# Attention and two MLPs in one kernel: in each layer's second product, the passes alternate between the two output halves

## The chip, the core and the metric

The kernel runs on one core of one Trainium2 chip. The core has a matrix engine (TensorE, "PE" in the profile; its weight loads are listed apart as "PEld"), VectorE ("DVE"), ScalarE ("ACT"), GpSimd ("POOL") and SyncE ("SP", which only issues DMAs here). They run side by side and wait for one another by semaphores. Matrix products are written into PSUM, which has 8 banks of 512 fp32 columns for each of 128 partitions; everything else lies in SBUF. The metric is the device time of one execution in microseconds, as the median of three runs; a separate, profiled execution gives the rows.

## What is computed

An attention over the channels (256 x 256 scores from 6016 tokens), and then two MLP layers of 256 -> 2048 -> 256 on the 6016 tokens, in fp32:

```python
qn = q / (np.linalg.norm(q, axis=1, keepdims=True) + 1e-06)
kn = k / (np.linalg.norm(k, axis=1, keepdims=True) + 1e-06)
s = kn.transpose(0, 2, 1) @ qn / tau
a = np.exp(s - s.max(-1, keepdims=True))
a /= a.sum(-1, keepdims=True) + 1e-09
x = (v @ a).reshape(6016, 256)
h = x @ w_in                                   # layer A
y1 = (h * np.clip(h + 3.0, 0.0, 6.0) / 6.0) @ w_out
h = y1 @ w2_in                                 # layer C
r = np.maximum(h, 0.0)
out = (r * r) @ w2_out
```

## The kernel before

The first 63 us compute the scores, the softmax, and the product of the attention matrix with the first weights (`aw`), so that layer A starts from `v`. The rest, some 1060 us, is the two MLP layers, and the change lies there.

**Three passes.** Every operand is split in two fp32r parts, a high and a low one (`aw_hi`, `aw_lo`, `g_hi`, `g_lo` and so on). A product is made of three matmuls that add into the same PSUM bank: high weights by high operand (line 366), high weights by low operand (line 367), low weights by high operand (line 368). One such matmul is called a pass here. Each has its own weight load of 128 x 128, and streams 502 columns, one token each.

**Tiles and steps.** The tokens stand in 12 blocks of 502 (`TB`), the 2048 hidden channels in 16 tiles of 128 (`HT`). With two layers there are 2 x 16 x 12 = 384 hidden tiles (`NT`), numbered t. TensorE goes through them in 384 steps: step t runs `make(t + 4)` and then `use(t)`. `make` is the first product of a layer for a later tile: six passes (two input tiles of 128 channels, three passes each), all into one of four PSUM banks, `H0 + f % 4`. `use` is the second product for tile t: it adds the tile's contribution to the 256 output channels, which stand in two halves of 128, each with a bank of its own (`Y1`, `Y1 + 1` for layer A, `Y2`, `Y2 + 1` for layer C). It too has six passes, three for each half m. The banks of `use` collect over the 16 tiles of a block and layer. Layers A and C alternate by blocks in a loop of 32 steps that runs ten times, with steps written out before and behind it.

**The other engines.** For each tile ScalarE reads the bank of the first product and writes `u` (line 508), VectorE multiplies it into the activation g (lines 631 and 634), ScalarE rounds that to `g_hi` (line 518), VectorE computes `g_lo` (line 549). `u`, `g_hi` and `g_lo` have four buffers each, taken by t modulo 4. `use(t)` waits, ahead of all its passes, for the semaphore `g_split`, which says that both parts of g are there. Its last pass raises `g_used`, on which the buffers of g and the copies of the output banks wait. The order on every engine is that in which the instructions are written.

**The end.** In the very last tile the last pass of the first half also raises `first_half_done`. ScalarE then copies the first half out of PSUM (line 535) and SyncE stores it (line 288); VectorE copies the second half after the last `g_used` (line 659) and SyncE stores that (line 290).

Of the kernel before, what the change touches and what calls it, by code (L numbers as in the profile page):

```python
# [26 lines left out]
P = 128  # L27
# [6 lines left out]
TB = 502  # L34
# [6 lines left out]
GB = 4  # L41
# [5 lines left out]
def attention_mlp_mlp(nc: bass.Bass, q: bass.AP, k: bass.AP, v: bass.AP, tau: bass.AP, w_in: bass.AP,  # L47
# [5 lines left out]
    CT = C // P  # L53
    HT = F // P
    NBLK = out.shape[0]
    NT = 2 * HT * NBLK
# [8 lines left out]
    def tile_at(t):  # L65
        if t < LOOP0:
            return "A", t // HT, t % HT
        if t < TAIL0:
            turn, p = divmod(t - LOOP0, PER)
            return ("C", turn, p) if p < HT else ("A", turn + 2, p - HT)  # L70
        p = t - TAIL0
        return "C", NBLK - 2 + p // HT, p % HT

    def at(n, i, per=PER):

        return n if i is None else n + i * per

    with ExitStack() as ctx:
# [3 lines left out]
        def sem(name):  # L82
            return ctx.enter_context(nc.semaphore(name))
# [39 lines left out]
        g_hi = in_tiles("g_hi", [P, GB, TB], F32R, 0)  # L123
        g_lo = in_tiles("g_lo", [P, GB, TB], F32R, GBYTES)
# [19 lines left out]
        ps = ctx.enter_context(nc.psum_tensor("ps", [P, 8, 512], F32))  # L144
# [43 lines left out]
        first_half_done = sem("first_half_done")  # L188
# [55 lines left out]
        def y2_bank(blk):  # L244

            return Y1 if blk == NBLK - 1 else Y2
# [70 lines left out]
        def aw_piece(n):  # L317

            pair, odd = n // 4 * 2, n % 4
            return (pair + odd % 2) * 512, odd // 2  # L320
# [5 lines left out]
        def _(pe):  # L326
# [9 lines left out]
            for c, n in enumerate(QK_CHUNKS):  # L336
                pe.wait_ge(qk_in[c], 32)
                for r in range(r0, r0 + n):
                    if r == SUMS_AT:
# [3 lines left out]
                        for m in range(CT):  # L343
                            last = nc.tensor.matmul(ps[:, QS, C + m:C + m + 1], acc[:, 0, 1, m * P:(m + 1) * P],
                                                    ones[:, 0:1], start=True, stop=True)
                        last.then_inc(sums_done, 1)
                    for m in range(CT):
                        last = nc.tensor.matmul(ps[:, SC + m, 0:C], k_sb[:, r, m * P:(m + 1) * P], q_sb[:, r, :],  # L348
                                                start=(r == 0), stop=(r == RG - 1))
# [7 lines left out]
            for m in range(CT):  # L357
                pe.wait_ge(exp_done, m + 1)
                for j in range(CT):
                    last = nc.tensor.transpose(ps[:, TR + m, j * P:(j + 1) * P],  # L360
                                               s_sb[:, m, j * P:(j + 1) * P], ident[:, :])
                last.then_inc(tr_done, 1)

            def three_passes(dst, w_hi, w_lo, x_hi, x_lo, first, final):

                nc.tensor.matmul(dst, w_hi, x_hi, start=first, stop=False)  # L366
                nc.tensor.matmul(dst, w_hi, x_lo, start=False, stop=False)  # L367
                return nc.tensor.matmul(dst, w_lo, x_hi, start=False, stop=final)  # L368


            for n in range(NAW):
                c0, m = aw_piece(n)
# [3 lines left out]
                for j in range(CT):  # L376
                    last = three_passes(ps[:, (AW0 + n) % 8, :], aT_hi[:, m, j, :], aT_lo[:, m, j, :],
                                        wi_hi[:, j, c0:c0 + 512], wi_lo[:, j, c0:c0 + 512], j == 0, j == CT - 1)
# [26 lines left out]
            def use(t, i):  # L405

                kind, blk, ht = tile_at(t)
                pe.wait_ge(g_split, at(t + 1, i))
                if t == 0:
                    pe.wait_ge(w_split, WOUT_PIECES)  # L410
                    pe.wait_ge(aw_split, NAW)
                if kind == "A" and ht == 0 and blk > 0:
                    pe.wait_ge(y1_split, at(blk, i, 1))
                if kind == "C" and ht == 0 and t == TAIL0 + HT:
                    pe.wait_ge(y1_split, NBLK)
                elif kind == "C" and ht == 0:
                    pe.wait_ge(y2_copied, at(blk + 1, i, 1))
                hi, lo = (wo_hi, wo_lo) if kind == "A" else (w2o_hi, w2o_lo)
                bank = Y1 if kind == "A" else y2_bank(blk if i is None else 0)
                for m in range(CT):  # L420
                    cols = slice(m * P, (m + 1) * P)
                    last = three_passes(ps[:, bank + m, 0:TB], hi[:, ht, cols], lo[:, ht, cols],
                                        g_hi[:, t % GB, :], g_lo[:, t % GB, :], ht == 0, ht == HT - 1)
                    if t == NT - 1 and m == 0:
                        last.then_inc(first_half_done, 1)
                last.then_inc(g_used, 1)

            def step(t, i=None):
                if t + LAG < NT:
                    make(t + LAG, i)  # L430
                if t >= 0:
                    use(t, i)
# [255 lines left out]
```

## Time and profile before

| what | value |
|---|---|
| device time, median of 3 runs | 1127.64 us (1125.78 to 1127.75) |
| span of the profiled execution | 1124.0 us |
| TensorE matmul busy | 1114.9 us (99%) |
| TensorE weight load busy | 921.3 us (82%) |
| VectorE, ScalarE busy | 578.0 us (51%), 505.7 us (45%) |
| share of the chain of waits on TensorE | 98% |

The span goes from the first to the last instruction of the one execution that was profiled; what lies around it is not in the profile. The busy time of TensorE counts passes that overlap their successors as they are drawn, so a busy TensorE is not one at its peak. The chain of waits is followed back from the last instruction, at each step to what released it; its pieces in order of time give the distance from one pass to the next.

### The profile page before, as it was taken

How to read it: one execution, taken by the hardware profiler on the slowest of the kernel's cores; microseconds unless marked ns; L12 is line 12 of the kernel's file. 1: busy time of each engine (PE TensorE's matmuls, PEld its weight loads, DVE VectorE, ACT ScalarE, POOL GpSimd, SP SyncE). 2: the span in 40 equal slices, each digit the busy share in tenths (PEclk: the TensorE clock that was granted, in tenths of full speed). 3: DMA queues.
4: the chain of work that ended last, by engine and by line, in shares of the span. 5: the costliest groups of instructions: out<-in, count | busy, mean ns of one | idle time of the engine just before them, and what ended most of it. 6: DMA issues, size and time to landing. Idle time of an engine off the chain costs nothing.

```text
span 1124.0 us, 13582 instructions
## 1 busy us (share of the span) xinstructions
PE 1114.9 (99%) x4882; PEld 921.3 (82%) x4882; DVE 578.0 (51%) x846; ACT 505.7 (45%) x865; POOL 0.8 (0%) x7
## 2 busy tenths in 40 slices
PE   8999999999999999999999999999999999999998
PEld 7888788888888888888888888888888888888887
DVE  6886445454454444544545445544445445454443
ACT  6675444444443444434444444444444444443443
POOL 0000000000000000000000000000000000000000
PEclk9999999999999999999999999999999999999999
DMA  9641000100100100100000010010010010000000
GB/s 359 249 150 38 1 1 1 37 0 0 37 0 0 37 0 0 37 0 0 13 23 0 0 37 0 0 37 0 0 37 0 0 37 0 0 18 1 0 19 19
DMA packets 13393, 33.28 MB, mean 30 GB/s; under 512 B 1216, under 2 KB 5568, under 8 KB 13376
## 3 DMA queue, kind: packets, MB, share of 16 engines
q1 hardware_dynamic: 13376, 33.05, 8.3%
q8 instruction: 11, 0.18, 0.1%
q14 instruction: 6, 0.05, 0.0%
HBM read 26.88 MB, written 6.17 MB: 29 GB/s over the span
## 4 chain that ended last, share of the span: by engine, by line
PE 98%; DVE 1%; DMA 1%; ACT 0%; SPq 0%; issue 0%
PE ps L368 32%; PE ps L366 32%; PE ps L367 32%; PE ps L348 3%; DMA k_sb<-in_k 1%; DVE norms L579 0%; DVE y_lo L610 0%; ACT y_hi L481 0%; DVE s_sb L584 0%; DVE top L587 0%; SPq L257 0%; DVE v_raw L659 0%; ACT s_sb L467 0%; DVE aT_lo L549 0%; PE ps L342 0%
## 5 line engine op out<-in xcount | busy, mean ns | idle before, releaser
L508 ACT ACTIVATE u<-ps 128x502 f32<-128x502 f32 x384 | 226.6, 590 | 589.1 <-PE ps L368 589.1
L634 DVE SCALAR_TENSOR_TENSOR u<-ps,u 128x502 f32<-128x502 f32 x192 | 130.7, 681 | 267.5 <-ACT u L508 267.4
L549 DVE TENSOR_TENSOR g_lo<-u,g_hi 128x502 fp32r<-128x502 f32 x384 | 258.8, 674 | 8.2 <-ACT g_hi L518 8.2
L631 DVE SCALAR_TENSOR_TENSOR u<-u,ps 128x502 f32<-128x502 f32 x192 | 130.1, 678 | 240.8 <-ACT u L508 240.0
L518 ACT ACTIVATE g_hi<-u 128x502 fp32r<-128x502 f32 x384 | 236.7, 616 | 0.3 <-PE ps L368 0.3
L368 PE MATMUL ps<-g_hi,w2o_lo 128*128 128x502 f32 x384 | 152.0, 396 | 0.0
L368 PE MATMUL ps<-g_hi,wo_lo 128*128 128x502 f32 x384 | 151.5, 394 | 0.0
L366 PE MATMUL ps<-g_hi,wo_hi 128*128 128x502 f32 x384 | 149.7, 390 | 1.0 <-DVE y_lo L610 1.0
L366 PE MATMUL ps<-v_hi,aw_hi 128*128 128x502 f32 x384 | 150.7, 392 | 0.0
L368 PE MATMUL ps<-v_hi,aw_lo 128*128 128x502 f32 x384 | 150.5, 392 | 0.0
L367 PE MATMUL ps<-g_lo,w2o_hi 128*128 128x502 f32 x384 | 150.4, 392 | 0.0
L367 PE MATMUL ps<-v_lo,aw_hi 128*128 128x502 f32 x384 | 150.3, 391 | 0.0
L366 PE MATMUL ps<-g_hi,w2o_hi 128*128 128x502 f32 x384 | 150.2, 391 | 0.0
L367 PE MATMUL ps<-g_lo,wo_hi 128*128 128x502 f32 x384 | 150.0, 391 | 0.0
L366 PE MATMUL ps<-y_hi,w2i_hi 128*128 128x502 f32 x352 | 138.0, 392 | 0.0
L368 PE MATMUL ps<-y_hi,w2i_lo 128*128 128x502 f32 x352 | 137.1, 389 | 0.0
L367 PE MATMUL ps<-y_lo,w2i_hi 128*128 128x502 f32 x352 | 137.0, 389 | 0.0
L367 PEld LDWEIGHTS ps<-v_lo,aw_hi 128*128 128x128 f32 x384 | 73.2, 191 | 15.6
L366 PEld LDWEIGHTS ps<-g_hi,wo_hi 128*128 128x128 f32 x384 | 72.4, 188 | 16.6 <-issue 1.5
L367 PEld LDWEIGHTS ps<-g_lo,w2o_hi 128*128 128x128 f32 x384 | 72.6, 189 | 16.1
L366 PEld LDWEIGHTS ps<-v_hi,aw_hi 128*128 128x128 f32 x384 | 72.8, 189 | 15.4
L367 PEld LDWEIGHTS ps<-g_lo,wo_hi 128*128 128x128 f32 x384 | 72.4, 189 | 15.8
(79 smaller groups left out, 845.4 us busy)
## 6 DMA issues: line engine op xcount, KB each, us to landing
v_raw<-in_v SPq DMA_DIRECT2D x12, 502.0 KB, 3.7
out_y<-y_sb SPq DMA_DIRECT2D x11, 502.0 KB, 3.3
q_sb<-in_q SPq DMA_DIRECT2D x10, 512.0 KB, 11.4
k_sb<-in_k SPq DMA_DIRECT2D x10, 512.0 KB, 12.5
w_raw<-in_w_out SPq DMA_DIRECT2D x8, 512.0 KB, 6.4
wi_raw<-in_w_in SPq DMA_DIRECT2D x4, 512.0 KB, 13.3
w_raw<-in_w_in SPq DMA_DIRECT2D x4, 512.0 KB, 4.3
q_sb<-in_q SPq DMA_DIRECT2D x2, 256.0 KB, 8.8
```

The costliest lines, as they stand in the source:

```text
L348: last = nc.tensor.matmul(ps[:, SC + m, 0:C], k_sb[:, r, m * P:(m + 1) * P], q_sb[:, r, :], start=(r == 0), stop=(r == RG - 1))
L366: nc.tensor.matmul(dst, w_hi, x_hi, start=first, stop=False)
L367: nc.tensor.matmul(dst, w_hi, x_lo, start=False, stop=False)
L368: return nc.tensor.matmul(dst, w_lo, x_hi, start=False, stop=final)
L508: nc.scalar.activation(u[:, f % UB, :], ps[:, H0 + f % HB, 0:TB], ACT.Relu, bias=3.0 if kind == "A" else 0.0).then_inc(u_ready, 1)
L518: nc.scalar.activation(g_hi[:, t % GB, :], u[:, t % UB, :], ACT.Copy).then_inc(g_hi_ready, 1)
L549: return nc.vector.tensor_tensor(out_, in_, hi.bitcast(F32), ALU.subtract)
L631: ins = nc.vector.scalar_tensor_tensor(out=u[:, f % UB, :], in0=u[:, f % UB, :], scalar=6.0, in1=h, op0=ALU.min, op1=ALU.mult)
L634: ins = nc.vector.scalar_tensor_tensor(out=u[:, f % UB, :], in0=h, scalar=0.0, in1=u[:, f % UB, :], op0=ALU.max, op1=ALU.mult)
```

## The change

Only `use` is changed. Its six matmuls stay the same, and each bank gets its three passes in the same order as before, but the loop over the passes is now the outer one and the loop over the halves the inner one.

```diff
-                for m in range(CT):
-                    cols = slice(m * P, (m + 1) * P)
-                    last = three_passes(ps[:, bank + m, 0:TB], hi[:, ht, cols], lo[:, ht, cols],
-                                        g_hi[:, t % GB, :], g_lo[:, t % GB, :], ht == 0, ht == HT - 1)
-                    if t == NT - 1 and m == 0:
-                        last.then_inc(first_half_done, 1)
+                x_hi, x_lo = g_hi[:, t % GB, :], g_lo[:, t % GB, :]
+                for n, (w, x) in enumerate(((hi, x_hi), (hi, x_lo), (lo, x_hi))):
+                    for m in range(CT):
+                        last = nc.tensor.matmul(ps[:, bank + m, 0:TB], w[:, ht, m * P:(m + 1) * P], x,
+                                                start=(ht == 0 and n == 0), stop=(ht == HT - 1 and n == 2))
+                        if t == NT - 1 and n == 2 and m == 0:
+                            last.then_inc(first_half_done, 1)
                 last.then_inc(g_used, 1)
```

What TensorE's instructions are in a row, before, in a step of the loop that belongs to layer C (`ps` is PSUM, `y_hi` and `y_lo` are the two parts of the block, `w2i` and `w2o` the weights of the layer's first and second product; a row is one pass, with its line, its weights behind the comma, and the semaphores that it waits for):

```order
L368 MATMUL ps<-y_hi,w2i_lo 128x502
L366 MATMUL ps<-g_hi,w2o_hi 128x502 [waits g_split]
L367 MATMUL ps<-g_lo,w2o_hi 128x502
L368 MATMUL ps<-g_hi,w2o_lo 128x502
L366 MATMUL ps<-g_hi,w2o_hi 128x502
L367 MATMUL ps<-g_lo,w2o_hi 128x502
L368 MATMUL ps<-g_hi,w2o_lo 128x502
L385 REGISTER_ALU
L366 MATMUL ps<-y_hi,w2i_hi 128x502 [waits g_ready]
```

The first three rows of the second product go into the first half's bank, the next three into the second half's. The same place after, where "x2" stands for two rows that read alike, one for each half:

```order
L368 MATMUL ps<-y_hi,w2i_lo 128x502
L423 MATMUL ps<-g_hi,w2o_hi 128x502 [waits g_split]
L423 MATMUL ps<-g_hi,w2o_hi 128x502
L423 MATMUL ps<-g_lo,w2o_hi 128x502 x2
L423 MATMUL ps<-g_hi,w2o_lo 128x502 x2
L385 REGISTER_ALU
L366 MATMUL ps<-y_hi,w2i_hi 128x502 [waits g_ready]
```

The six passes stand between the same neighbours and behind the same wait, all on line 423; each operand of g is now read twice in a row, once for each half.

The end of TensorE's program, before, with the last tile's six passes:

```order
L368 MATMUL ps<-g_hi,w2o_lo 128x502
L366 MATMUL ps<-g_hi,w2o_hi 128x502 [waits g_split]
L367 MATMUL ps<-g_lo,w2o_hi 128x502
L368 MATMUL ps<-g_hi,w2o_lo 128x502
L366 MATMUL ps<-g_hi,w2o_hi 128x502
L367 MATMUL ps<-g_lo,w2o_hi 128x502
L368 MATMUL ps<-g_hi,w2o_lo 128x502
L78 UNCONDITIONAL_BRANCH
```

And the same end after:

```order
L423 MATMUL ps<-g_hi,w2o_lo 128x502 x2
L423 MATMUL ps<-g_hi,w2o_hi 128x502 [waits g_split]
L423 MATMUL ps<-g_hi,w2o_hi 128x502
L423 MATMUL ps<-g_lo,w2o_hi 128x502 x2
L423 MATMUL ps<-g_hi,w2o_lo 128x502 x2
L78 UNCONDITIONAL_BRANCH
```

The last pass of the first half, which raises `first_half_done`, was the third of the six and is now the fifth.

## Rows read from the trace of the kernel before

**Rows 1.** The page: busy time of TensorE, and its granted clock in 40 slices.
```profile
PE 1114.9 (99%) x4882; PEld 921.3 (82%) x4882; DVE 578.0 (51%) x846; ACT 505.7 (45%) x865; POOL 0.8 (0%) x7
...
PEclk9999999999999999999999999999999999999999
```

**Rows 2.** The page: the chain of waits by engine and by line.
```profile
PE 98%; DVE 1%; DMA 1%; ACT 0%; SPq 0%; issue 0%
PE ps L368 32%; PE ps L366 32%; PE ps L367 32%; PE ps L348 3%; DMA k_sb<-in_k 1%; DVE norms L579 0%; DVE y_lo L610 0%; ACT y_hi L481 0%; DVE s_sb L584 0%; DVE top L587 0%; SPq L257 0%; DVE v_raw L659 0%; ACT s_sb L467 0%; DVE aT_lo L549 0%; PE ps L342 0%
```

**Rows 3.** The chain in order of time: start us, length us, what.
```profile
70.98 0.26 PE ps L368
...
512.16 0.26 PE ps L368
...
523.17 0.26 PE ps L368
...
1106.69 0.26 PE ps L368
```

**Rows 4.** Passes by line and shape: xcount | busy us, mean ns of one | idle.
```profile
L368 PE MATMUL ps<-g_hi,w2o_lo 128*128 128x502 f32 x384 | 152.0, 396 | 0.0
L368 PE MATMUL ps<-g_hi,wo_lo 128*128 128x502 f32 x384 | 151.5, 394 | 0.0
...
L368 PE MATMUL ps<-v_hi,aw_lo 128*128 128x502 f32 x384 | 150.5, 392 | 0.0
L367 PE MATMUL ps<-g_lo,w2o_hi 128*128 128x502 f32 x384 | 150.4, 392 | 0.0
L367 PE MATMUL ps<-v_lo,aw_hi 128*128 128x502 f32 x384 | 150.3, 391 | 0.0
L366 PE MATMUL ps<-g_hi,w2o_hi 128*128 128x502 f32 x384 | 150.2, 391 | 0.0
L367 PE MATMUL ps<-g_lo,wo_hi 128*128 128x502 f32 x384 | 150.0, 391 | 0.0
L366 PE MATMUL ps<-g_hi,wo_hi 128*128 128x502 f32 x384 | 149.7, 390 | 1.0 <-DVE y_lo L610 1.0
...
L368 PE MATMUL ps<-y_hi,w2i_lo 128*128 128x502 f32 x352 | 137.1, 389 | 0.0
L367 PE MATMUL ps<-y_lo,w2i_hi 128*128 128x502 f32 x352 | 137.0, 389 | 0.0
```

**Rows 5.** TensorE in order of time, one second product: start us, length us, what.
```profile
522.77 0.39 PE L367 MATMUL ps<-g_lo,w2o_hi 128*128 128x502 f32 x1
523.00 0.42 PE L368 MATMUL ps<-g_hi,w2o_lo 128*128 128x502 f32 x1
523.26 0.40 PE L366 MATMUL ps<-g_hi,w2o_hi 128*128 128x502 f32 x1
523.49 0.39 PE L367 MATMUL ps<-g_lo,w2o_hi 128*128 128x502 f32 x1
523.72 0.42 PE L368 MATMUL ps<-g_hi,w2o_lo 128*128 128x502 f32 x1
523.98 0.40 PE L366 MATMUL ps<-y_hi,w2i_hi 128*128 128x502 f32 x1
```

**Rows 6.** Weight loads of the second product by line and shape, as rows 4.
```profile
L367 PEld LDWEIGHTS ps<-g_lo,w2o_hi 128*128 128x128 f32 x384 | 72.6, 189 | 16.1
...
L366 PEld LDWEIGHTS ps<-g_hi,w2o_hi 128*128 128x128 f32 x384 | 72.4, 189 | 15.3
```

**Rows 7.** All engines in order of time, the tail: columns as rows 5.
```profile
1119.96 0.59 ACT L535 ACTIVATE v_raw<-ps 128x502 f32<-128x502 f32 x1 [4.10 <-PE ps L368]
...
1120.58 0.34 SPq L288 DMA_DIRECT2D out_y<-v_raw  x1
1120.64 0.68 DVE L659 COPY v_raw<-ps 128x502 f32<-128x502 f32 x1 [4.06 <-PE ps L368]
1121.35 0.33 SPq L290 DMA_DIRECT2D out_y<-v_raw  x1
```

## The prediction

> **What bounds the kernel now.** I read the page first: TensorE is busy for 1114.9 us of the 1124.0 us span, and its granted clock stands at 9 tenths or more in every slice [rows 1]. A busy TensorE need not be the bound, so the chain of waits comes next: 98% of the span is TensorE, 32% on each of the lines 366 to 368, which are the three passes of a product [rows 2]. No other engine has more than 1%. So the time is the number of passes times the distance from one to the next, and no wait of another engine has to be removed or can be put in the way cheaply. The distance is read from the chain in order of time: from 512.16 to 523.17 us four steps of 12 passes run, 11.01 us or 229 ns a pass [rows 3]. In all there are 4608 such passes (384 steps of 12), 2304 of them in the second products: 2304 x 229 ns = 528 us is what the change touches.
>
> The groups by shape tell whether a bank's succession costs anything inside those 229 ns [rows 4]. Each pass in the profile is drawn longer than the distance (it overlaps its successor), but a larger mean there means a later successor. In the second product, lines 366 and 367 are always followed by a pass into the same bank: 391, 390, 392 and 391 ns. Line 368 is always followed by a pass into another bank: 396 and 394 ns. In the first product, line 367 is followed by the same bank (391 and 389 ns) and line 368 by another bank in one of two cases (392 and 389 ns). So adding twice in a row into a bank shows no price at all; if anything, the switch does.
>
> The step drawn out in time says where those 4 ns come from [rows 5]: at 523.00 and 523.72 us line 368 takes 0.42 us and the next pass starts 0.26 us later, where the other passes stand 0.23 us apart. In the chain there are 142 such pieces of 0.26 us, 129 of line 368 and 13 of line 366, the first at 70.98 and the last at 1106.69 us [rows 3]; nearly all lie in steps that use the first of the four g buffers. They recur every fourth step (512.16 and 523.17 us, 11.01 us apart), so they are no chance events: they go with the buffer and with what ScalarE and VectorE do at that moment. 142 x (0.26 - 0.23) us = 4.3 us is all that they cost.
>
> **The change part by part.** Nothing is added or removed: 2304 passes, as many weight loads, the same semaphores. ScalarE, VectorE and SyncE get the same instructions. Four things move.
>
> First, the banks. In each of 384 second products four successions into the same bank (two in each half) turn into switches: 1536 in all, and all six passes of the product are now followed by a switch. What a switch costs is bounded by rows: 395 - 391 = 4 ns if line 368 of the second product is typical of switches, that is 1536 x 4 ns = +6.1 us; and about 0 by line 368 of the first product, which is within 1 ns of line 367 though half of its passes are followed by a switch [rows 4]. Below nothing, it is bounded by the best group: if the same-bank passes at 391 ns came down to the 389 ns seen, 1536 x 2 ns = -3.1 us. I take 0: the first product is the cleaner case, since its passes have the same shape and its switches do not fall on the long pieces, which are what lifts the 396 and 394 ns: 129 x 30 ns over 768 passes is 5 ns each.
>
> The Trainium skill, TensorE: Matmul & The Clock Gate (section Back-to-back issue gap), gives a formula by which 502 columns would follow each other after an estimated 212 ns, 17 ns less than the 229 ns here. If the bank were what holds the passes apart, the page's figure would make the change worth an estimated 1536 x 17 ns = 26 us. The rows of the first product disagree: five of its six successions stay in one bank, and they are as long as the rest.
>
> Second, the weights. Before, passes one and two of a half load the same weights twice in a row; now no two loads in a row are the same. A repeated load is not cheaper: 189 ns for the repeat (line 367), 189 ns for the new one (line 366) [rows 6]. It hides behind a pass of 229 ns either way, with 40 ns to spare. I take 0.
>
> Third, the order in which the moving operand is read: high, low, high, high, low, high becomes high, high, low, low, high, high. No wait hangs on it, since the wait for the low part stands ahead of all six passes. What it can do is move the long pieces. The ones at the sixth pass of a product keep their place, operand and successor; those at the third pass now read the low part instead of the high one. If all go, -4.3 us; if every one of the four new switches in the 96 steps on the first buffer becomes long, 384 x 30 ns = +11.5 us. I take 0, because the long pieces follow the buffer and the moment, and neither changes.
>
> Fourth, the tail. In the last product the first half is finished by the fifth pass instead of the third, two passes or 0.46 us later. ScalarE's copy then starts at 1120.42 instead of 1119.96 us, its 0.59 us end at 1121.01, and SyncE issues the first store at about 1121.04 instead of 1120.58, for 0.34 us, to 1121.38. VectorE's copy ends at 1121.32 as before, so the second store goes out at about 1121.39 instead of 1121.35 us [rows 7]. That is +0.04 us, and up to +0.4 us if the two stores, now nearer to each other, slow one another by all of the lost lead. I take +0.1 us. Inside the loops nothing else waits for a half: the copies of both banks wait for the sixth pass, which stays last.
>
> **The sum.** 1124.0 + 0 + 0 + 0 + 0.1 = 1124.1 us of span. The span of the profiled execution is 3.6 us under the median of the unprofiled runs, 1127.64 us (1125.78 to 1127.75), by what lies around the span; the forecast is therefore 1127.7 us. A measurement of this kernel can tell about 0.2%, or 2.3 us, from no change.
>
> **The rivals.** *A switch of banks has a price.* It ends slower: 1536 switches x 4 ns, with the tail, 1133.8 us; if instead the long pieces spread over the new switches, 1139. For it: 129 of 142 long pieces stand just ahead of a switch. Against it: the change from the first product to the second is a switch too, in every step, and has no such piece in the chain. It is slower from 1.5 ns a switch on (1536 x 1.5 ns = 2.3 us).
>
> *The long pieces go away.* -4.3 us, so 1123.5 us; for it, their dependence on what is read at one moment; against it, that 82 of the 129, counted by their place in the step, are the sixth pass of a product (as the one at 523.72 us [rows 5]), which the change leaves as it is.
>
> *Adding into one bank twice in a row has a small price.* -3.1 us, so 1124.6 us, faster than the forecast by 0.3%. Against it: lines 366 and 367, with the same bank behind them, have the shorter means.
>
> *The clock falls.* TensorE would be granted 1.2 instead of 2.4 GHz for some of the passes. If one in fifty of the 528 us ran at half the clock, +10.6 us: 1138 us. Against it: the clock never fell [rows 1], with a switch at least twice in every step, and idle time between passes is not created. The Trainium skill, TensorE: Matmul & The Clock Gate (section A second HAM failure mode: psum-queue depth-cycling), tells of a kernel that cycled through banks and lost clock by it, which speaks against the change; the trace does not bear that out, as the first products already run in four banks by turns.
>
> **How the numbers follow.** Forecast, within 0.2% of before, time 1127.7 us with a range of its own from 1125.4 to 1130.0: 0.62. A switch has a price, or the long pieces spread, slower by over 0.2%: 0.19. The clock falls: 0.02. The long pieces go away: 0.12. The same bank has a price: 0.05. So faster 0.17, within 0.2% 0.62, slower 0.21. The range reaches down to the end of the long pieces, 1123.5 us, and up to the 4 ns a switch, 1133.8 us, rounded in to 1133.5; beyond it lie the clock, the spread of the long pieces to all new switches, and what was not thought of, less than 2 in 10.
>
> **What would show it.** In the profile of the changed kernel the second product has one line for its six passes. If its six groups (two for each weight and operand) stay at 390 to 396 ns and the chain shows some 100 to 180 pieces of 0.26 us, the forecast's steps hold. If all six rise to 394 ns or more, the switch has a price. If the pieces of 0.26 us at the sixth pass disappear too, they hung on the order and not on buffer and moment. If a slice of the granted clock falls, it is the clock. In the tail, the copy on ScalarE should start two passes later and the second store not more than 0.1 us later, measured from the last pass. The prediction is wrong if four steps no longer take 10.98 to 11.03 us: 25 ns more or less in each of the 96 fours is 2.4 us.

## The result: 0.55% faster, and the profile after

The changed kernel takes 1120.49 us (median; 1120.08 to 1120.93) against 1126.88 us before, a ratio of 0.9945 with a 95% interval from 0.9932 to 0.9958. That is faster, where no change was forecast, and it lies below both ranges of the prediction: the forecast's own, from 1125.4 us, and the whole one, from 1123.5 us.

The page of the changed kernel has the same limit as [rows 1, 2]: TensorE is busy for 99% of the span, its granted clock stands at 9 tenths or more in every slice, and the chain of waits is 98% TensorE. The second product is now line 423.

```profile
span 1118.9 us, 13582 instructions
...
PE 1110.2 (99%) x4882; PEld 919.5 (82%) x4882; DVE 578.0 (52%) x846; ACT 506.1 (45%) x865; POOL 0.8 (0%) x7
...
PEclk9999999999999999999999999999999999999999
...
PE 98%; DVE 1%; DMA 1%; ACT 0%; SPq 0%; issue 0%
```

The span is 5.1 us shorter. From the start of the first pass of layer A to the start of the last pass of all, it was 1056.71 us before and is 1051.45 us after: 5.26 us, a little more than the span lost. The front is 0.2 us shorter and the tail 0.4 us longer. So the passes themselves stand closer. The groups by shape (count, busy us, mean ns, idle), to be held against [rows 4]:

```profile
L368 PE MATMUL ps<-v_hi,aw_lo 128*128 128x502 f32 x384 | 149.9, 390 | 0.0
...
L368 PE MATMUL ps<-y_hi,w2i_lo 128*128 128x502 f32 x352 | 136.8, 389 | 0.0
L423 PE MATMUL ps<-g_hi,wo_hi 128*128 128x502 f32 x384 | 119.1, 391 | 1.0 <-DVE y_lo L611 1.0
L423 PE MATMUL ps<-g_hi,w2o_hi 128*128 128x502 f32 x384 | 118.7, 390 | 0.0
L423 PE MATMUL ps<-g_hi,w2o_lo 128*128 128x502 f32 x384 | 118.5, 390 | 0.0
L423 PE MATMUL ps<-g_hi,wo_lo 128*128 128x502 f32 x384 | 118.3, 389 | 0.0
L423 PE MATMUL ps<-g_lo,wo_hi 128*128 128x502 f32 x384 | 118.0, 388 | 0.0
L423 PE MATMUL ps<-g_lo,w2o_hi 128*128 128x502 f32 x384 | 118.0, 389 | 0.0
```

The two groups of low weights fell from 396 and 394 ns to 390 and 389 ns. The high weights by low g fell by 3 ns. (The busy time in these groups shrinks for another reason: two passes of one group now overlap.) In the chain in order of time a second product can now be one piece of six passes:

```profile
509.25 1.37 PE ps L423 x6
...
520.14 1.37 PE ps L423 x6
...
547.46 1.40 PE ps L423 x6
550.22 1.34 PE ps L423 x6
...
558.44 1.40 PE ps L423 x6
```

The four steps that took 11.01 us before [rows 3] take 10.89 us (509.25 to 520.14), but the four from 547.46 to 558.44 us take 10.98 us, where the same four took 11.02 us. So a change made alike in every step did not pay alike. Counted from the starts of the passes over all steps, what tells them apart is not the layer of the second product but the place from which the first product of the same step, just ahead of it, reads its block. In the 176 steps where that is `y1_hi` and `y1_lo`, a step went from 2.752 to 2.725 us on average, 4.7 us in all. In the other 204, where it is a buffer of v (`v_hi` and `v_lo` also hold the last block of y1), all that was gained is 0.5 us.

Counted in the same way, 143 passes of the second product stood 0.25 us or more ahead of their successor before, and 49 do after, all on the first place of a product. Of these, 48 lie in steps on the third g buffer (the pieces of 1.40 us), and in each the first product just ahead reads a buffer of v. The loss of 94 such passes accounts for some 2.5 of the 5.3 us; the rest is ordinary passes, 0.9 ns shorter on average in the second product and 0.3 ns in the first.

### The profile page after: what moved, and what is told of

Read it like the earlier page. It is cut to its first block, busy times and chain, and to the rows that moved or that the text cites. A ratio compares the mean times of both kernels' runs of the same rounds, so it can differ in the third digit from the quotient of the medians.

```text
span 1118.9 us, 13582 instructions
## 1 busy us (share of the span) xinstructions
PE 1110.2 (99%) x4882; PEld 919.5 (82%) x4882; DVE 578.0 (52%) x846; ACT 506.1 (45%) x865; POOL 0.8 (0%) x7
## 4 chain that ended last, share of the span: by engine, by line
PE 98%; DVE 1%; DMA 1%; ACT 0%; SPq 0%; issue 0%
PE ps L423 47%; PE ps L366 16%; PE ps L367 16%; PE ps L368 16%; PE ps L348 3%; DMA k_sb<-in_k 1%; DVE norms L580 0%; DVE y_lo L611 0%; ACT y_hi L482 0%; DVE s_sb L585 0%; DVE top L588 0%; SPq L257 0%; DVE v_raw L660 0%; ACT s_sb L468 0%; DVE aT_lo L550 0%
## 5 line engine op out<-in xcount | busy, mean ns | idle before, releaser
L423 PE MATMUL ps<-g_hi,wo_hi 128*128 128x502 f32 x384 | 119.1, 391 | 1.0 <-DVE y_lo L611 1.0
L423 PE MATMUL ps<-g_hi,w2o_hi 128*128 128x502 f32 x384 | 118.7, 390 | 0.0
L423 PE MATMUL ps<-g_hi,w2o_lo 128*128 128x502 f32 x384 | 118.5, 390 | 0.0
L423 PE MATMUL ps<-g_hi,wo_lo 128*128 128x502 f32 x384 | 118.3, 389 | 0.0
L423 PE MATMUL ps<-g_lo,wo_hi 128*128 128x502 f32 x384 | 118.0, 388 | 0.0
L423 PE MATMUL ps<-g_lo,w2o_hi 128*128 128x502 f32 x384 | 118.0, 389 | 0.0
L368 PEld LDWEIGHTS ps<-v_hi,aw_lo 128*128 128x128 f32 x384 | 72.7, 189 | 15.7
```

The source lines that it names most:

```text
L423: last = nc.tensor.matmul(ps[:, bank + m, 0:TB], w[:, ht, m * P:(m + 1) * P], x, start=(ht == 0 and n == 0), stop=(ht == HT - 1 and n == 2))
```

## The experiments

The kernel before was timed again beside each group of runs; its medians there lie between 1126.0 and 1127.9 us. "MLP stretch" means, as above, from the first pass of layer A to the last pass of all in the profiled execution. Ahead of it lies the front, which took from 62.9 to 66.2 us in the profiled executions, whatever the kernel, so the stretch tells kernels apart better than the medians do. The runs are numbered e1 to e17 in the order of the expectations below. In some of these kernels the line numbers are a few higher than before.

### Banks or operands: the two parts of the change taken apart

The change does two things at once: the banks alternate, and the parts of g are read as high, high, low, low, high, high instead of high, low, high, high, low, high. Two kernels do one of them each (`passes` lists half, weights, operand):

```diff
 # e1: banks alternate, g read in the old order
+ passes = ((0, hi, x_hi), (1, hi, x_lo), (0, lo, x_hi), (1, hi, x_hi), (0, hi, x_lo), (1, lo, x_hi))
 # e2: one half after the other, g read in the new order
+ passes = ((0, hi, x_hi), (0, lo, x_hi), (0, hi, x_lo), (1, hi, x_lo), (1, hi, x_hi), (1, lo, x_hi))
```

> The second product alternates between the two banks as in the changed kernel, but reads g in the old order: high, low, high, high, low, high (half 0 high weights by high g, half 1 high weights by low g, half 0 low by high, half 1 high by high, half 0 high by low, half 1 low by high). If the succession in one bank was what cost (theory B), this is as fast as the changed kernel: ratio 0.994 to 0.996, second product 1364 ns a step. If the order in which g is read is what matters (theory O), it is as slow as before: ratio 0.999 to 1.001, 1377 ns, long passes of 0.255 us on third and sixth place in steps on the first g buffer. If every rearrangement draws a new set of coincidences between TensorE's reads and the other engines (theory C), the long passes stand in other places or are fewer, and the ratio lies anywhere from 0.993 to 1.003.

Measured (e1): 1128.01 us, ratio 1.001 (1.0001 to 1.002). The MLP stretch is 1056.70 us, that of the kernel before to 10 ns; in the profiled execution the front (65.8 us) and the tail (4.1 us) are longer. TensorE in order of time (start us, length us, what), the step that answers to [rows 5]:

```profile
524.79 0.39 PE L425 MATMUL ps<-g_hi,w2o_hi 128*128 128x502 f32 x1
525.02 0.39 PE L425 MATMUL ps<-g_lo,w2o_hi 128*128 128x502 f32 x1
525.25 0.42 PE L425 MATMUL ps<-g_hi,w2o_lo 128*128 128x502 f32 x1
525.51 0.40 PE L425 MATMUL ps<-g_hi,w2o_hi 128*128 128x502 f32 x1
525.74 0.39 PE L425 MATMUL ps<-g_lo,w2o_hi 128*128 128x502 f32 x1
525.97 0.42 PE L425 MATMUL ps<-g_hi,w2o_lo 128*128 128x502 f32 x1
526.23 0.40 PE L366 MATMUL ps<-y_hi,w2i_hi 128*128 128x502 f32 x1
```

Although every pass here goes to the other bank than the one ahead, and the halves of the weights come in another order, the lengths are those of before, with the long passes at the third and sixth place.

> The halves stay one after the other, three passes into one bank and three into the other as before, but g is read in the order of the changed kernel: high, high, low, low, high, high (half 0: high weights by high g, low by high, high by low; half 1: high by low, high by high, low by high). Theory B: as before, ratio 0.999 to 1.001. Theory O: as the changed kernel, ratio 0.994 to 0.996, no long pass in the second product. Theory C: anywhere from 0.993 to 1.003, with long passes at places of its own.

Measured (e2): 1120.52 us, ratio 0.9955 (0.9942 to 0.9969); MLP stretch 1051.39 us against 1051.45 us in the changed kernel. The same step (1.37 us from 520.07 to 521.44 where it was 1.43, and no long pass):

```profile
520.07 0.39 PE L425 MATMUL ps<-g_hi,w2o_hi 128*128 128x502 f32 x1
520.30 0.39 PE L425 MATMUL ps<-g_hi,w2o_lo 128*128 128x502 f32 x1
520.52 0.62 PE L425 MATMUL ps<-g_lo,w2o_hi 128*128 128x502 f32 x2
520.98 0.39 PE L425 MATMUL ps<-g_hi,w2o_hi 128*128 128x502 f32 x1
521.21 0.39 PE L425 MATMUL ps<-g_hi,w2o_lo 128*128 128x502 f32 x1
521.44 0.39 PE L366 MATMUL ps<-y_hi,w2i_hi 128*128 128x502 f32 x1
```

Three passes in a row into one bank, and the full gain. The alternation of the banks, which is what the change is about, is worth nothing inside the MLP stretch. The order in which the streamed operand is read is worth all of it; the order of the weights, which differs from before in e1 and from the changed kernel in e2, nothing.

### The other engines made quiet

> The kernel before, with the elementwise work on u and g (ScalarE's two and VectorE's two instructions per tile) cut to 8 of 502 columns from tile 32 on; this part of the computation is left out, and TensorE keeps all its passes. Theory B: the 0.255 us passes stay, since TensorE's order is the same: four steps still take 11.01 us. Theory O, if it needs only TensorE's own reads: they stay too. Theory C: without the other engines' reads and writes they go, four steps take 10.9 us or less, and all six places of the second product have the same mean.

```diff
- nc.scalar.activation(g_hi[:, t % GB, :], u[:, t % UB, :], ACT.Copy)
+ nc.scalar.activation(g_hi[:, t % GB, 0:cut(t)], u[:, t % UB, 0:cut(t)], ACT.Copy)   # cut: 8 from t = 32 on
```

(One of four instructions is shown; the other three are cut in the same way.) Measured (e3): one run, 1125.76 us, with the span of before to 0.1 us. ScalarE and VectorE are busy 19% and 20% instead of 45% and 51%, and the long passes are where they were; in order of time:

```profile
522.83 0.20 ACT L521 ACTIVATE g_hi<-u 128x8 fp32r<-128x8 f32 x1
522.97 0.17 DVE L637 SCALAR_TENSOR_TENSOR u<-ps,u 128x8 f32<-128x8 f32 x1 [2.45 <-ACT u L511]
523.02 0.42 PE L371 MATMUL ps<-g_hi,w2o_lo 128*128 128x502 f32 x1
...
523.07 0.17 DVE L552 TENSOR_TENSOR g_lo<-u,g_hi 128x8 fp32r<-128x8 f32 x1
523.27 0.40 PE L369 MATMUL ps<-g_hi,w2o_hi 128*128 128x502 f32 x1
...
523.74 0.42 PE L371 MATMUL ps<-g_hi,w2o_lo 128*128 128x502 f32 x1
```

The second long pass, at 523.74 us, has no other engine's work beside it at all. In the whole trace 142 of the 143 long passes of the second product are left. So they are no meeting with ScalarE or VectorE. Theory C, which was also the one in the prediction, falls.

> The changed kernel with the same cut: elementwise work on u and g on 8 of 502 columns from tile 32 on, that part of the computation left out. Theory B: it stays about 5 us under the quiet kernel before. Theory C: it equals the quiet kernel before within 1.5 us, since what told them apart was the meeting with the other engines.

Measured (e4): 1120.71 us in one run, span 1118.9 us, that of the changed kernel. The 5 us stay without the other engines.

### The first product in the new order

> The second product as before; in the first product the six passes read the block in the order high, high, low of the first input tile and low, high, high of the second, all into one bank as before. Theory R (a pass that reads the same operand as the one ahead saves time, whatever the operand is): the first product gains as the second did, ratio 0.994 to 0.996, about 13 ns a step there. Theory A (the gaps follow from the SBUF addresses that successive passes read, so each operand order draws a pattern of its own): the ratio is anywhere from 0.993 to 1.005, and layers A and C, whose blocks lie at other addresses, move by different amounts.

> The changed kernel, with the first product reading in the new order too (high, high, low; low, high, high). Theory R: the two gains add up, ratio 0.988 to 0.991. Theory A: the gains do not add up; anywhere from 0.990 to 1.003.

The edit, in the first product, where all six passes add into one bank (input tile, weights, operand):

```diff
+ passes = ((0, hi, x_hi), (0, lo, x_hi), (0, hi, x_lo), (1, hi, x_lo), (1, hi, x_hi), (1, lo, x_hi))
```

Measured: with the first product alone (e5) 1120.68 us, ratio 0.9954 (0.9940 to 0.9968); with both (e6) 1120.68 us, ratio 0.9955 (0.9941 to 0.9969). Each order alone gains 0.5%, and the two do not add up, so a repeated operand does not save a fixed time. The number of e5 came out in the band of theory R, but not by its mechanism. Its first products became 1.1 us shorter in all, and its second products, whose order is that of the kernel before, 4.6 us. The step of [rows 5] had two long passes and has none here:

```profile
520.47 0.38 PE L368 MATMUL ps<-g_hi,w2o_lo 128*128 128x502 f32 x1
520.70 0.39 PE L366 MATMUL ps<-g_hi,w2o_hi 128*128 128x502 f32 x1
...
521.15 0.39 PE L368 MATMUL ps<-g_hi,w2o_lo 128*128 128x502 f32 x1
521.38 0.39 PE L402 MATMUL ps<-y_hi,w2i_hi 128*128 128x502 f32 x1
```

So what is read in the first product ahead changes the passes of the second. Both runs speak against R.

### The addresses of g

Each row of g has 502 columns, 2008 bytes. By the layout that the kernel's text gives, the four buffers of `g_hi` start 192, 152, 112 and 72 bytes above a multiple of 512 bytes from the weights (2008 is 40 short of 2048), those of `g_lo` 32, 504, 464 and 424. Two kernels give each buffer 512 columns, so that all of g starts alike:

```diff
-        g_hi = in_tiles("g_hi", [P, GB, TB], F32R, 0)
+        g_hi = in_tiles("g_hi", [P, GB, 512], F32R, 0)[:, :, 0:TB]      # g_lo and u likewise
```

> The kernel before, with the buffers of u and g 2048 bytes apart instead of 2008 (512 columns allotted, 502 used); no instruction changes its place. Theory R: nothing changes, ratio 0.999 to 1.001. Theory A: the four buffers of g start at like addresses, so steps on them no longer differ: the spread of the second product over the four buffers (1346 to 1434 ns before) falls under 20 ns, and the time moves.

> The changed kernel with the same padding of u and g. Theory R: ratio 0.994 to 0.996 as without padding. Theory A: its distance to the padded kernel before need not be 0.5%; it may vanish or turn.

Measured: the old order (e7) 1116.90 us, ratio 0.9918 (0.9901 to 0.9934); the new order (e8) 1117.44 us, ratio 0.9922 (0.9905 to 0.9939). The MLP stretch is 1048.191 and 1048.186 us, equal to 5 ns. With the addresses of g alike, the order of its two parts is worth nothing, and the padding alone gives more than the change did. Behind first products that read from the same place, the four buffers now have the same second product to within 1 ns (but for one step with a wait, early in layer A).

> The kernel before, with u and g 96 bytes higher in SBUF and nothing else changed (stride 2008 as before). If the gaps follow from the addresses that successive passes read (theory A), the passes of the second product get other lengths though no instruction changes its place: long passes on other buffers or none, ratio anywhere from 0.990 to 1.004. If only the difference in address within g matters, and not where g lies to the blocks, the second product keeps its 1377 ns and its long passes, ratio 0.999 to 1.001.

> The changed kernel with the same shift of 96 bytes. Theory A: its time moves too, and its distance to the shifted kernel before is not the 0.55% of the unshifted pair, of either sign. If the order of reads saved by itself: again 0.4 to 0.7% under the shifted kernel before.

The edit adds 96 bytes to the three offsets and changes nothing else. Measured: the old order (e9) 1119.65 us, ratio 0.9945 (0.9929 to 0.9962); the new order (e10) 1121.10 us, ratio 0.9958 (0.9944 to 0.9973). Moving g by 96 bytes gives the kernel before as much as the change gave, and after that the new order brings nothing; the MLP stretch is 1050.97 and 1051.58 us. The step of [rows 5] in the old order, with g moved, has no pass of 0.26 us:

```profile
519.88 0.39 PE L368 MATMUL ps<-g_hi,w2o_lo 128*128 128x502 f32 x1
520.11 0.39 PE L366 MATMUL ps<-g_hi,w2o_hi 128*128 128x502 f32 x1
...
520.57 0.39 PE L368 MATMUL ps<-g_hi,w2o_lo 128*128 128x502 f32 x1
520.80 0.38 PE L366 MATMUL ps<-y_hi,w2i_hi 128*128 128x502 f32 x1
```

### All streamed rows alike

> The kernel before with u, g and all blocks of both layers' inputs (v, y1) in rows of 512 columns, so that every operand that TensorE streams in the two layers starts at a multiple of 2048 bytes from the others; a weight tile of the attention moves to make room. Theory A: all 12 passes of a step take about 227 ns, as the second product did with g alone padded; 2720 ns a step in both layers against 2730 on average there, about 1113 us. If like addresses are good only within g: the first product stays at 1354 to 1376 ns, about 1117 us.

> The changed kernel with the same layout. Theory A: with all starting addresses alike the order of operands has nothing left to change: within 0.1% of the kernel before in that layout. Otherwise it differs by 0.2% or more.

The edit pads `v_hi`, `v_lo`, `y1_hi`, `y1_lo` and the first block in the same way; all then start a whole number of 512 bytes from each other and from the weights. Measured: 1100.22 us in the old order (e11), ratio 0.9767 (0.9751 to 0.9783), and 1099.88 us in the new one (e12), ratio 0.9767 (0.9751 to 0.9783). The MLP stretch is 1030.229 us in both. A step, from the first pass of one to that of the next (old order):

```profile
511.86 0.39 PE L366 MATMUL ps<-y_hi,w2i_hi 128*128 128x502 f32 x1
...
514.54 0.39 PE L366 MATMUL ps<-y_hi,w2i_hi 128*128 128x502 f32 x1
...
517.22 0.39 PE L366 MATMUL ps<-y_hi,w2i_hi 128*128 128x502 f32 x1
```

Every step takes 2.68 us, or 223.3 ns a pass on average, in both layers (apart from two waits early in layer A); before it was 11.01 / 4 = 2.75 us. This was better than the 1113 us that theory A expected, and it beats both kernels of the case by far more than the change did.

### What the addresses have to be alike to

With all rows alike, one question is whether that alone counts. The next kernels move all streamed rows together and leave the weights where they are (an unused tensor of 32, 64 or 128 bytes is placed ahead of them):

> The kernel before with all streamed operands in rows of 512 columns (as in the all-padded run), and all of them 32 bytes higher, so that their starts leave 32 bytes over a multiple of 128. Theory A1 (what counts is where a row starts against a multiple of 128 bytes): about as slow as 64 over, 2720 ns a step, ratio 0.986 to 0.992. Theory A2 (what counts is only that all rows start alike): 2680 ns a step, ratio 0.975 to 0.979.

> The same, 64 bytes higher. In the kernel before with g alone padded, g started 64 bytes over a multiple of 128 and its passes took 226.7 ns; with all padded, on multiples of 128, 223.3 ns. Theory A1: 226.7 ns a pass, 2720 ns a step, ratio 0.988 to 0.992. Theory A2: 2680 ns, ratio 0.975 to 0.979.

> The same, 128 bytes higher: again on multiples of 128. Theories A1 and A2 both: 2680 ns a step, ratio 0.975 to 0.979. If it is slower, multiples of 256 are what counts.

Measured: 1121.65 us at 32 bytes (e13; ratio 0.9958, 0.9943 to 0.9972), 1114.78 us at 64 (e14; 0.9898, 0.9881 to 0.9914) and 1116.70 us at 128 (e15; 0.9915, 0.9898 to 0.9931). The MLP stretch is 1051.69, 1045.58 and 1045.57 us. A step of the run at 64 bytes, from the fourth pass of a second product to that of the next, takes 2.72 us:

```profile
513.03 0.39 PE L367 MATMUL ps<-g_hi,w2o_hi 128*128 128x502 f32 x1
...
515.75 0.39 PE L367 MATMUL ps<-g_hi,w2o_hi 128*128 128x502 f32 x1
```

At 128 bytes it is 2.72 us on average (2.714 and 2.725 by turns, from tile to tile), at 32 bytes 2.74 us. Alike among themselves is not enough, so A2 falls; and multiples of 128 are not good in themselves, so A1 falls too. But the shift had also moved the streamed rows against the weights. The last two kernels place the unused tensor ahead of everything, so that weights and rows move together:

> The all-padded kernel before, with everything in SBUF 128 bytes higher, the weights too (in the run just before, the streamed operands alone were 128 bytes higher, and a step took 2720 ns). Theory D (what counts is how the starts of the streamed rows lie to those of the weights): 2680 ns a step as in the all-padded kernel, ratio 0.975 to 0.979. Theory S (what counts is where a streamed row itself starts): 2720 ns, ratio 0.988 to 0.993.

> The same with 64 bytes in place of 128. Theory D: 2680 ns a step, ratio 0.975 to 0.979. Theory S: 2720 ns, as with the streamed operands alone 64 bytes higher, ratio 0.988 to 0.992.

Measured: 1099.44 us at 128 bytes (e16), ratio 0.9750 (0.9733 to 0.9766), and 1100.58 us at 64 (e17), ratio 0.9758 (0.9742 to 0.9775). The MLP stretch is 1030.236 us in both, against 1030.229 us in e11. The step is 2.68 us again, here with 128 bytes:

```profile
512.42 0.39 PE L367 MATMUL ps<-g_hi,w2o_hi 128*128 128x502 f32 x1
...
515.10 0.39 PE L367 MATMUL ps<-g_hi,w2o_hi 128*128 128x502 f32 x1
```

So what counts is how the start of a streamed row lies to the start of the weights (theory D): at a whole number of 512 bytes a pass takes 223.3 ns on average; at 64 or 128 bytes more, 226.7 ns; at 192 bytes more (g in the first padded pair), 226.3 ns in the second product; at 32 bytes more, 228 ns. Where rows with different distances follow each other, as in the kernel before, passes take from 220 to 256 ns, and e2, e5 and e9 show that the order of the reads and the addresses set which.

## Why the prediction was wrong, by its own steps

**The bound** was read rightly: passes times distance, no wait of another engine, and so it stayed.

**First, the banks: right.** Nothing was the value taken, and e1 and e2 show it: alternating alone leaves the MLP stretch as it was (1056.70 against 1056.71 us), the other half of the change alone gives all of the gain. The rival "a switch has a price" falls with that, and so does "adding into one bank twice in a row has a small price", though its 1124.6 us lay on the right side of the forecast.

**Second, the weights: right.** In e1 they come in another order and the MLP stretch stays within 10 ns.

**Third, the order of the operand: this step failed.** It took 0 "because the long pieces follow the buffer and the moment, and neither changes". The buffer was right, the moment was not: e3 took the other engines' work away and the long passes stayed. What they follow is the address of the buffer (e9: 96 bytes higher, and they are gone) and which rows are read ahead of it (e2 and e5), and the second of these is just what the change moves: -5.3 us in the MLP stretch, where 0 was taken, and 10.89 us for four steps, outside the 10.98 to 11.03 that the prediction set as its own bound. The text had the right candidate in hand, that what it can do "is move the long pieces", and then priced it by a cause that had only been inferred from the pieces returning every fourth step. That they returned so exactly does not tell a meeting with other engines from something in TensorE's own reads, since both come back with the buffer every four steps. In particular the 82 long passes at the sixth place, which were to stay, went too; the prediction had named that as the sign that they "hung on the order and not on buffer and moment".

**The price of that step** was too narrow as well. -4.3 us counted the long pieces alone. But the ordinary passes moved too, and they gave about half of the 5.3 us. A bound would have come from the spread of the steps: the second product took 1347 to 1433 ns depending on the buffer and on the layers of the two products in the step, though its instructions are the same. The rival *The long pieces go away* comes nearest, at -4.3 us, but by luck: 49 long passes remained or were new, so these gave some 2.5 us, and passes that it did not count gave the rest.

**Fourth, the tail: right in kind, at the upper end.** The first half's copy starts at 1114.95 us, 0.22 us ahead of the second's, and the second store goes out 0.09 us after VectorE's end (1115.85 us) instead of 0.03 us. The two stores now run closer, and from the start of the last pass to the end it is 4.17 us instead of 3.76 us: +0.4 us, where 0.1 was taken and 0.4 was the bound. This is the alternation's own price, once in a run: in all seven kernels that alternate the tail is 3.98 to 4.17 us, in the twelve others 3.61 to 3.88 us. Why the tail is longer by more than those 0.06 us was not tested.

```profile
1114.95 0.59 ACT L536 ACTIVATE v_raw<-ps 128x502 f32<-128x502 f32 x1 [4.56 <-PE ps L423]
1115.17 0.68 DVE L660 COPY v_raw<-ps 128x502 f32<-128x502 f32 x1 [4.07 <-PE ps L423]
1115.57 0.34 SPq L288 DMA_DIRECT2D out_y<-v_raw  x1
1115.94 0.43 SPq L290 DMA_DIRECT2D out_y<-v_raw  x1
```

**The base of the sum** was off by about 2 us: what lies around the span was taken as 3.6 us, from the median of other executions. The changed kernel's profiled execution took 1120.73 us with a span of 1118.9 us, so 1.8 us lies around it; with as much, the profile of before (1124.0 us) fits its fastest execution, 1125.78 us.

**The clock** did not fall, with four more switches of banks in every step (0.999 to 1.0 of full speed in the four executions); the rival has no support.

## What to carry to other kernels

When a kernel is bound by back-to-back matmuls and like passes have unlike lengths that repeat exactly, look at where the streamed rows start in SBUF before reordering anything: here padding rows of 502 columns to 512, so that streamed rows and weights start whole multiples of 512 bytes apart, gave 2.3 to 2.5% (e11, e12, e16, e17), four times what the reordering gave, and then the order no longer mattered. A reordering changes several things at once (banks, weights, operands), so run the halves of it alone before believing the one it is named after. A bound on such an edit should be as wide as the spread between like passes, not as wide as its outliers.

## What the runs showed of the hardware that was not expected

In this kernel a pass that loads 128 columns of weights and streams 502 took, on average, 223.3 ns or 226.3 to 228 ns depending on how far the streamed row starts from the weights, and the mean over the mixed rows of the kernel before was 229 ns. With rows at whole multiples of 512 bytes from the weights every step took 2.68 us, though the weights' start moves by 512 bytes or more from tile to tile; with 128 bytes added it was 2.714 and 2.725 us by turns, so there a move by 512 bytes is not quite neutral.

The Trainium skill, TensorE: Matmul & The Clock Gate (section Step-by-step: what each phase is for), says that the matrix engine reads the streamed operand and the weights through two independent ports and that loading the next weights takes no read bandwidth of SBUF from the running matmul. The runs here do not fit that as it stands, since moving the rows against the weights by 64 bytes costs 40 ns in a step of 12 passes (e14), and moving both together costs nothing (e17).

What stays open: that the two reads meet in SBUF is the nearest reading of this, but it is argued, not shown: no run counts such meetings or streams without loading weights. The weights lay alike against multiples of 512 bytes in all tiles, so a pass whose weights lie differently from its neighbours' was not tried, nor, with all rows alike, distances other than 0, 32, 64 and 128 bytes; whether 256 would do as well as 512 is not known. And no rule was found that gives the length of a pass from the distances of its own row and the rows ahead of it; the pattern of the kernel before is shown, not derived.
